# Attention and two MLPs in one kernel: the order of weight preparation

**Trace summary.** The page is one execution under the profiler, slowest core; times in us unless marked ns, Lnnn a source line. Parts: engine busy times, 40 slices in busy tenths (PEclk is TensorE's granted clock), DMA queues, the critical chain, the costliest instruction groups (busy, mean ns, idle before and its releaser), DMA issues.

```text
span 2088.2 us, 26112 instructions
## 1 busy us (share of the span) xinstructions
PE 2068.0 (99%) x9276; PEld 1725.2 (83%) x9276; DVE 1599.6 (77%) x2441; ACT 1194.6 (57%) x2059; POOL 1.7 (0%) x8
## 2 busy tenths in 40 slices
PE   9999999999999999999999999999999999999998
PEld 7778888888888888888888788888888888888887
DVE  5798888877778777777778877777777777777765
ACT  4666666555565555555556655555555555555554
POOL 0000000000000000000000000000000000000000
PEclk9999999999999999999999999999999999999999
DMA  9402021210202101011102011011011010110111
GB/s 323 110 19 71 31 71 51 58 30 11 56 25 41 31 11 41 24 17 30 42 9 90 21 41 41 1 41 38 3 41 31 9 41 4 38 41 1 40 21 20
DMA packets 223987, 86.90 MB, mean 42 GB/s; under 512 B 193488, under 2 KB 212944, under 8 KB 221296
## 3 DMA queue, kind: packets, MB, share of 16 engines
q1 hardware_dynamic: 219888, 84.73, 15.7%
q10 hardware_dynamic: 3968, 0.49, 0.2%
HBM read 60.29 MB, written 24.90 MB: 41 GB/s over the span
## 4 chain that ended last, share of the span: by engine, by line
PE 94%; DVE 4%; issue 1%; ACT 1%; DMA 0%; DVEq 0%; SPq 0%; ACTq 0%
PE bank L404 16%; PE bank L406 16%; PE bank L405 16%; PE bank L395 14%; PE bank L397 14%; PE bank L396 14%; PE bank L587 2%; PE bank L558 1%; DVE gl L883 1%; DVE g_sb L910 1%; DVE wsl L883 0%; PE bank L501 0%; PE bank L499 0%; PE bank L497 0%; PE bank L521 0%
## 5 line engine op out<-in xcount | busy, mean ns | idle before, releaser
L404 PE MATMUL bank<-gh,oh 128*128 128x512 f32 (+1 forms) x1536 | 595.6, 388 | 5.1 <-DVE ol L883 4.5
L406 PE MATMUL bank<-gh,ol 128*128 128x512 f32 (+1 forms) x1536 | 595.3, 388 | 0.0
L405 PE MATMUL bank<-gl,oh 128*128 128x512 f32 (+1 forms) x1536 | 595.2, 388 | 0.0
L395 PE MATMUL bank<-xh,wsh 128*128 128x512 f32 (+1 forms) x1344 | 525.6, 391 | 1.6 <-DVE wsl L883 1.0
L396 PE MATMUL bank<-xl,wsh 128*128 128x512 f32 (+1 forms) x1344 | 520.9, 388 | 0.0
L397 PE MATMUL bank<-xh,wsl 128*128 128x512 f32 (+1 forms) x1344 | 520.7, 387 | 0.0
L883 DVE TENSOR_TENSOR gl<-g_sb,gh 128x512 fp32r<-128x512 f32 (+1 forms) x768 | 491.4, 678 | 3.4 <-ACT gh L643 3.3
L643 ACT ACTIVATE gh<-g_sb 128x512 fp32r<-128x512 f32 (+1 forms) x768 | 460.2, 620 | 14.6 <-DVE g_sb L910 14.6
L643 ACT ACTIVATE p_sb<-bank 128x512 f32<-128x512 f32 (+1 forms) x384 | 227.9, 594 | 335.5 <-PE bank L397 335.3
L910 DVE SCALAR_TENSOR_TENSOR g_sb<-g_sb 128x512 f32<-128x512 f32 (+1 forms) x576 | 395.3, 686 | 19.6
L404 PEld LDWEIGHTS bank<-gh,oh 128*128 128x128 f32 x1536 | 288.4, 188 | 65.4 <-issue 7.5
(11 more groups left out here) (98 smaller groups left out, 916.3 us busy)
## 6 DMA issues: line engine op xcount, KB each, us to landing
y_mid<-xf SPq DMA_DIRECT2D x10, 1024.0 KB, 4.8
xf<-y_mid SPq DMA_DIRECT2D x10, 1024.0 KB, 5.4
out<-xf SPq DMA_DIRECT2D x160, 64.0 KB, 2.1
v_sb<-in_v SPq DMA_DIRECT2D x72, 128.0 KB, 3.2
qk<-in_q SPq DMA_DIRECT2D x12, 512.0 KB, 4.6
qk<-in_k SPq DMA_DIRECT2D x12, 512.0 KB, 5.6
w_raw<-in_moe_w_in SPq DMA_DIRECT2D x32, 128.0 KB, 3.9
o_raw<-in_moe_w_out SPq DMA_DIRECT2D x16, 256.0 KB, 3.7
```

The lines of the kernel that those rows point to most:

```text
L395: nc.tensor.matmul(ps[:, 0:n], wsh[:, c, cols], ah, start=first, stop=False, skip_group_check=not first)
L404: nc.tensor.matmul(ps, oh[:, half, c, cols], gh[:, g, 0:n], start=first, stop=False)
L405: nc.tensor.matmul(ps, oh[:, half, c, cols], gl[:, g, 0:n], start=False, stop=False)
L406: return nc.tensor.matmul(ps, ol[:, half, c, cols], gh[:, g, 0:n], start=False, stop=last)
```

**Old kernel.**

| what | value |
|---|---|
| time, median of 3 | 2089.32 us |
| span of the profiled execution | 2088.2 us |
| TensorE (PE) matmuls busy | 2068.0 us, 99% |
| VectorE (DVE) busy | 1599.6 us, 77% |
| ScalarE (ACT) busy | 1194.6 us, 57% |
| TensorE's mean granted clock | 0.999 of full speed |
| chain that ended last | PE 94%, DVE 4%, issue 1%, ACT 1% |

**Reference program.**

```python
# q, k, v: (2, 6080, 256); w_in: (256, 2048); w_out: (2048, 256), for each MLP
qn = q / (norm(q, axis=1) + 1e-6)
kn = k / (norm(k, axis=1) + 1e-6)
s = kn.transpose(0, 2, 1) @ qn / tau            # 256 x 256 for each batch
a = exp(s - s.max(-1));  a /= a.sum(-1) + 1e-9
x = (v @ a).reshape(12160, 256)
x = maximum(x @ w_in1, 0) ** 2 @ w_out1
x = maximum(x @ w_in2, 0) ** 2 @ w_out2
```

**Change tried.** Three things are moved; no arithmetic changes. The splits of w_out come right behind those of w_in, ahead of the sums of squares on VectorE and of the x splits on ScalarE. The loads of w_in for batch 2 are issued five periods ahead of their fold instead of one. The second MLP's w_in is loaded, combined and split in periods 90 to 97 instead of 95 to 102.

```diff
+    W_AHEAD = 5
...
     def w_chunk(k):
             if 0 <= k < QUADS - 1:
                 return k + 1
-            for s, u in ((1, PAIRS - 1), (2, LAYER - 1)):
-                c = k - (u * QUADS + QUADS - 1)
+            for s, first in ((1, PAIRS * QUADS - 1), (2, LAYER * QUADS - 6)):
+                c = k - first
                 if 0 <= c < QUADS:
                     return s * QUADS + c
...
     # the load queue, in each step
-                j = w_chunk(step + 1)
+                j = w_chunk(step + W_AHEAD)
                 if j is not None and QUADS <= j < 2 * QUADS:
                     load_w(j)
                 j = w_chunk(step + 1)
                 if j is not None and j >= 2 * QUADS:
                     load_w2(j)
...
     # ScalarE, beside_late
                 u, p = divmod(k, QUADS)
+                j = o_chunk(k)
+                if j is not None:
+                    split_o(j)
                 if u + 1 < UNITS:
                     if p == 4:
                         split_x(u + 1, 0)
...
-                j = o_chunk(k)
-                if j is not None:
-                    split_o(j)
                 if raw_half(k) is not None:
                     square_raw(raw_half(k))
...
     # VectorE, beside_late
                 j = w_chunk(k)
                 if j is not None:
                     split_w(j)
+                j = o_chunk(k)
+                if j is not None:
+                    split_o(j)
                 if k < 4:
                     add_early((0, 3, 4, 6)[k], (3, 4, 6, 7)[k])
...
                 if raw_half(k) is not None:
                     add_raw(raw_half(k))
-                j = o_chunk(k)
-                if j is not None:
-                    split_o(j)
```

**Estimate beforehand.** The prediction took TensorE, busy 99% of the span, to bound the kernel. First stage 5.4, batch 2 load 1.5 and second MLP's w_in 0.5 us sum to 7.4 us, giving 2081.9 us, range 2079.8 to 2085.2.

**After the run.** Change in run time: -0.26%.

The kernel after takes 2083.46 us (median of 7 runs, 2082.56 to 2083.94) against 2089.32 us before (7 runs, 2087.07 to 2090.36). The medians differ by 5.9 us, or 0.28%; the ratio estimated from all runs is 0.9974, with a 95% interval from 0.9963 to 0.9985, so the kernel is faster beyond the noise. The profiled executions differ by 6.3 us in their spans. The times of the kernel before stand in two groups: in 25 further executions eight took 2087.19 to 2088.03 us and seventeen 2089.08 to 2091.36 us; the profile is of the slower group, and none of the faster was kept, so what sets them apart is open.

What follows compares the result with a forecast made beforehand.

Steps and rivals of the forecast that it cites:

- TensorE's waits are what the change can give back: Whole kernel: TensorE is busy 99% of the span, so only its waits, and the clock lost after them, can be won.
- The first stage, forecast at 5.4 us: First periods: w_out splits ahead of VectorE's adds of squares save 4.5 - 0.3 + 1.7 - 0.5 = 5.4 us.
- the old waits with their clock loss, 5.9 us: First stage: 4.5 us of waits for w_out's low parts, less 0.3 in the second MLP, plus 1.7 us of clock.
- a new wait on VectorE: First stage, two periods later: VectorE nearly full, 11.51 of 12 us, so about 0.5 us of the gain is lost.
- VectorE's next additions come when they came: First stage: VectorE's work is only reordered, so its next additions come at the same times as before.
- 1.7 us for the clock: Behind the 2.33 us wait for w_out: clock at 0.72 over 6 us, so 0.28 x 6 = 1.7 us lost.
- The load, forecast at 1.5 us: Batch 2's w_in load leaves before the v tile's wait in the same queue, removing a 1.5 us wait.
- The second MLP's w_in, forecast at 0.5 us: Made five periods sooner, it leaves the w_out splits (1.0 + 0.3 us) but meets next unit's x splits; counted 0.5 us.
- Slower, by 1.5 us in each of eight periods: Short units with x splits: eight combinations and splits cost about 1.5 us each, 12 lost against 6.9 won, 2094 us; chance 0.02.

**Why the prediction was right, and which sizes were off.**

The forecast was 2081.9 us, in a range of 2079.8 to 2085.2 us, with 0.88 for faster by over 0.2%. The kernel took 2083.46 us against 2089.32 us before, faster by 5.9 us (0.28%). The main cause is TensorE's wait of 2.33 us for w_out's first low part, with two more of 0.92 us: VectorE added squares before it made those parts. With the new order of the w_out splits alone the first stage (from the first up product to the fold of w_in's piece 7) became 3.2 us shorter (76.29 against 79.51 us) and the kernel took 2086.07 us against 2089.93 us. The rest came in two other places, the folds of batch 2 (1.8 us) and the passage to the second MLP (1.8 us).

**TensorE's waits are what the change can give back: right.** VectorE and ScalarE are as busy as before, 1599 and 1195 us. The whole gain is TensorE standing still less, and running at full clock where it stood still.

**The first stage, forecast at 5.4 us: right in mechanism, 3.3 us measured.** This was the term most in error. The prediction took the old waits with their clock loss, 5.9 us, and subtracted 0.5 us for a new wait on VectorE. Both numbers were too small. With VectorE's early adds of squares narrowed to a few columns TensorE ran the stage without a wait, 6.8 us faster than before, so with that work gone 6.8 us was there to be won; the forecast had left out what a wait costs beyond its length. With the adds in place 3.5 us of it came back as other waits: the narrowing took the kernel from 2083.46 to 2079.81 us. The reorder leaves VectorE's total alone, and that total was too large for the stage: in two of its periods VectorE was busy for 12.49 and 12.69 us, where TensorE without waits needs 11.94 us. The statement that VectorE's next additions come when they came held for the first of them, which started 13.85 us behind the first product before and 13.84 us after.

**1.7 us for the clock: confirmed by itself.** The granted clock was 0.72 over the 6 us behind the wait. With eight useless matmuls put into the wait of the kernel before, which ended at the same moment, the stretch from the first product to the fold behind that wait became 1.62 us shorter (27.50 against 29.12 us, one profile each), matmuls starting 0.23 us apart in place of 0.42 to 0.43 us, which are the two levels of 2.4 and 1.2 GHz. The Trainium skill's page "TensorE: Matmul & The Clock Gate", section "Wait — 56ns, not 53.3ns?", gives 426.7 ns between starts of 512-column matmuls on the slow clock and 215.7 ns on the fast one. The trace agrees for the slow clock; on the fast one this kernel's f32 products start 0.227 us apart (nine steps in 2.04 us).

**The load, forecast at 1.5 us: 1.8 us.** The w_in transfer of batch 2 was issued right behind a v tile's, once that tile's buffer came free. Issued five periods ahead alone it took the folds of batch 2 from 528.33 to 526.55 us; the kernel's time, 2088.53 us against 2089.93 us, is by itself within the noise. The recorded wait of 1.51 us left out what a wait costs beyond its length. The size of this wait changed from kernel to kernel (1.51, 1.24, 0.99 and 0.41 us, and no recorded wait with the useless matmuls) with the load left where it was, so 1.8 us is the gain against this trace and not a constant.

**The second MLP's w_in, forecast at 0.5 us: 1.8 us, from two larger numbers.** The prediction took its gain from the recorded waits, 1.3 us, and set 0.8 us against it. Made five periods sooner alone, it took periods 96 to 103 from 86.30 to 81.61 us, a gain of 4.7 us, and added 2.9 us to the periods before them. The direction of both was forecast. The price was put down to the next unit's x splits, which the weight work now meets; the runs showed another link that is needed for it. ScalarE's split of w_in waits for VectorE's combination, and ScalarE's copy of a partial sum, which TensorE waits for, stands behind it in the list. With the split moved behind the copy this price went entirely (431.68 against 434.67 us, 431.79 us before), and the kernel took 2079.99 us. The x work may still have its part: the waits stand only in the four periods that follow or hold it, and no run took it out.

**Slower, by 1.5 us in each of eight periods: it did not happen.** Four of those periods have a wait each, of 0.30 to 0.59 us, 1.9 us together, and the price is 2.9 us in all.

**The whole.** Between fixed points of the profiles the three places sum to 6.9 us against 7.4 forecast: a first stage too high by 2.1 us was nearly balanced by the others, low by 1.6 us. That the total came close owes something to this balance. The profiled spans differ by 6.3 us because the kernel after began its products 0.57 us later, in code that did not change, and the medians by 5.9 us.

**What to carry to other kernels.**

A wait that is removed gives back its length, the time until starts are at their usual distance again and any clock it cost, up to the point where the engine it waited for falls behind elsewhere. To find that point, compare that engine's busy time in a period with the period that TensorE would need without waits (here 12.49 and 12.69 us against 11.94 us), and test it by making the work there vanish. When engine A waits for engine B in a row of the profile, read B's own list just before: here ScalarE was idle for 1.6 us in front of a split whose result was less urgent than the copy behind it, and swapping the two was worth 3.5 us, more than half as much as the change itself. All but 0.5 us of that came ahead of the second MLP; in the first stage the swap mostly moved the waits elsewhere.

Order an in-order engine's list by when its results are needed. Moving work into a period with room may not help if it lands ahead of that period's urgent step: adds evened out over five periods came out at 2079.30 us against 2079.20 us with four of the seven in the first, which is no difference.

**What the runs showed of the hardware.**

A wait of TensorE of 2.33 us was followed by a stretch at a mean granted clock of 0.72, and one of 1.69 us at nearly the same place, with the split on ScalarE moved, by 6 us at full clock. The stall of 2.33 us filled with eight throwaway matmuls, so that 0.50 us of it was left, kept the full clock (one profile). What makes the difference between 2.33 and 1.69 us was not tested further.

A recorded wait costs more than its length. A wait of 0.80 us at 88.96 us of the kernel after cost 1.06 us by the distance between starts: 1.18 + 0.34 us where 0.46 us is the rule. The recorded idle time counts from the modelled end of the matmul before, 0.39 us behind its start, while the next normally starts after 0.23 us; the first matmul behind the wait takes a further 0.11 us. The Trainium skill's page "TensorE: Matmul & The Clock Gate" has the same two quantities apart: its section "Single matmul latency" gives (398 + N) / 2.4 ns for one bf16 matmul, by which an estimate for 512 columns is 379 ns, and its section "Back-to-back issue gap" about 216 ns between two. The profile's 0.39 us is near the first, but rests on modelled ends, so it does not confirm it; the starts are 0.227 us apart here.

Waits too short to be recorded count as well. In periods 96 to 103 of the kernel before, the five recorded waits sum to 1.6 us, while these periods took 4.7 us longer than in the kernel after. By the distances between starts those five cost 2.4 us, and four matmuls without a recorded wait started 0.22 to 0.28 us late (at 1149.19, 1165.08, 1172.19 and 1176.53 us). Time between two fixed points shows this; the list of waits does not.
